# Attention ahead of two expert layers: set-up copies on another engine, weight chunks spread over more steps, four weight rests after the attention

## What was changed

Four table copies go from VectorE to ScalarE, and TensorE's step 0 waits for them (`tables_put`). TensorE's warming products wait for one table fewer, and GpSimd clears only the padding of `k_pad`. The router's weights are loaded after the third batch's k, r and v. The first expert's chunks are loaded at the steps of `LOAD_AT` and rounded at those of `HI_AT`; the rests of the first four are made at steps 3, 5, 7 and 9, and the other four after the attention, once the first window's low halves exist. The first window's zeros are written in two halves at steps 3 and 4 with a semaphore of their own. Row 15 is scaled a step earlier, and the rows of the group before the last two are scaled ahead of the last steps' logits. Two new semaphores, `tables_put` and `first_filled`, are not shown.

```diff
@@ -476,9 +478,11 @@
             else:
                 eng.wait_ge(out1_tiles, BT * (s // SLICES + 1))
 
-        HI_AT = (1, 2, 3, 4, 5, 6, 7, 8)
-        LO_AT = (2, 3, 4, 5, 6, 7, 8, 9)
-        FILL_AT = 6
+        LOAD_AT = (0, 0, 2, 5, 8, 9, 10, 11)
+        HI_AT = (2, 4, 6, 8, 11, 13, 15, 17)
+        LO_AT = (3, 5, 7, 9)
+        FILL_AT = (3, 4)
+        consts_due = []
 
 
         ROUTE_AT = ((5, 6, 7, 8), (9, 10, 11, 12), (13, 14, 15, 16), (17, 18, 19, 19), (21, 21, 22, 22))
@@ -488,7 +492,7 @@
         SCALE_IN, STORE_AFTER = {}, {}
         for (first, n), (_, _, _, shares) in zip(GROUPS, ROUTE_AT):
             for b in range(n):
-                step = shares + 1 + (b if shares + n < STEPS else b // 2)
+                step = min(shares + 1 + b, STEPS - 2) if shares + n < STEPS else shares + 1 + b // 2
                 SCALE_IN.setdefault(step, []).append(first + b)
                 STORE_AFTER.setdefault(min(step + 1, STEPS - 1), []).append(first + b)
         for i in range(STEPS - B, STEPS):
@@ -528,10 +532,6 @@
             sp.dma_start(bonus_u[:], u.rearrange("h d -> (h d)").partition_broadcast(P)).then_inc(u_in, 16)
             sp.dma_start(r_in[:, 1, :, 0:D], rows_in(r, 0, 1)).then_inc(loaded[1], 16)
             sp.dma_start(heads(v_in[:, 1, :]), rows_in(v, 0, 1)).then_inc(loaded[1], 16)
-            sp.dma_start(router[:, :, 0:E], w_gate.rearrange("(c p) e -> p c e", p=P),
-                         allow_slow_non_contiguous=True).then_inc(router_in, 16)
-            sp.dma_start(router[:, :, E:2 * E], w_output_gate.rearrange("(c p) e -> p c e", p=P),
-                         allow_slow_non_contiguous=True).then_inc(router_in, 16)
 
             def load_chunk(e, f):
                 land = raw[:, f % RAW, :]
@@ -546,9 +546,17 @@
                 sp.dma_start(x_sorted[bass.ds(row, W), :].rearrange("(t p) n -> p t n", p=WP),
                              zeros[0:WP, :].unsqueeze(1).to_broadcast([WP, WT, ROW])).then_inc(filled, 16)
 
-            for b in range(2, B):
-                load_qkv(0, b)
-                load_chunk(0, b - 2)
+            def fill_first(half):
+                sp.dma_start(x_sorted[half * W // 2:(half + 1) * W // 2, :].rearrange("(t p) n -> p t n", p=WP),
+                             zeros[0:WP, :].unsqueeze(1).to_broadcast([WP, WT // 2, ROW])).then_inc(first_filled, 16)
+
+            load_qkv(0, 2)
+            sp.dma_start(router[:, :, 0:E], w_gate.rearrange("(c p) e -> p c e", p=P),
+                         allow_slow_non_contiguous=True).then_inc(router_in, 16)
+            sp.dma_start(router[:, :, E:2 * E], w_output_gate.rearrange("(c p) e -> p c e", p=P),
+                         allow_slow_non_contiguous=True).then_inc(router_in, 16)
+            load_qkv(0, 3)
+            load_chunk(0, 0)
             for c in range(1, CH):
                 for b in range(B):
                     i = B * (c - 1) + b
@@ -556,13 +564,13 @@
                     sp.wait_ge(bonus_done, i + 1)
                     sp.wait_ge(y_mm, i + 1)
                     load_qkv(c, b)
-                    if i + 2 >= RAW and i + 2 < FC1:
-                        sp.wait_ge(w_split, i + 3 - RAW)
-                    if i + 2 < FC1:
-                        load_chunk(0, i + 2)
-                    if i == FILL_AT:
+                    for f in range(1, FC1):
+                        if i == LOAD_AT[f]:
+                            wait(sp, w_split, f + 1 - RAW)
+                            load_chunk(0, f)
+                    if i in FILL_AT:
                         sp.wait_ge(zeros_made, 1)
-                        fill(0)
+                        fill_first(FILL_AT.index(i))
             sp.wait_ge(x_stored, 16 * STEPS)
             load_first_rows(sp, 0)
             sp.wait_ge(tables_made, 1)
@@ -591,7 +599,7 @@
 
             def next_rows(j):
                 row = sp.value_load(window_row[0:1, bass.ds(j, 1)], min_val=0, max_val=E * REGION - W)
-                turned_due, put_due, filled_due = sp.to_reg(KC * j), sp.to_reg(16 * j), sp.to_reg(16 * j + 16)
+                turned_due, put_due, filled_due = sp.to_reg(KC * j), sp.to_reg(16 * j), sp.to_reg(16 * j)
                 sp.wait_ge(xs_turned, turned_due)
                 sp.wait_ge(filled, filled_due)
                 sp.wait_ge(tokens_put, put_due)
@@ -657,7 +665,7 @@
             pool.iota(region_i[:], pattern=[[REGION, E]], base=0, channel_multiplier=0).then_inc(route_iotas, 1)
             pool.iota(edge_i[:], pattern=[[W, E]], base=0, channel_multiplier=0).then_inc(route_iotas, 1)
             pool.iota(window_i[:], pattern=[[1, WINP]], base=0, channel_multiplier=0).then_inc(route_iotas, 1)
-            pool.memset(k_pad[:], 0.0).then_inc(pads_clear, 1)
+            pool.memset(k_pad[:, :, :, D:HALF], 0.0).then_inc(pads_clear, 1)
             pool.wait_ge(pads_clear, 1)
 
             def lo_chunk(j, f):
@@ -712,9 +720,12 @@
             for i in range(2, STEPS):
                 attention_step(i)
                 if i == min(STORE_AFTER):
-                    pool.wait_ge(filled, 16)
+                    pool.wait_ge(first_filled, 16 * len(FILL_AT))
                 for n in STORE_AFTER.get(i, ()):
                     store_rows(n)
+            pool.wait_ge(x_lo_made, KC)
+            for f in range(len(LO_AT), FC1):
+                lo_chunk(0, f)
 
             def combine(s):
                 gate = gate_number(s)
@@ -833,6 +844,7 @@
             settle()
             for keep in keep_by.values():
                 done(dve.memset(keep[:, :, 0:1], 0.0))
+            consts_due.append(steps[0])
             dve.wait_ge(clears_made, 2)
 
             step = 2
@@ -969,18 +981,13 @@
             dve.tensor_tensor(w128[:], z[:, :, P:P + 1].rearrange("p q o -> p (q o)"),
                               z[:, :, P:P + 1].rearrange("p q o -> p (q o)"), ALU.mult).then_inc(w128_made, 1)
             dve.memset(bank[5][:, 0:PAIRS * D], 0.0).then_inc(clears_made, 1)
-            dve.wait_ge(tables_cast, 4)
-            done(dve.tensor_copy(seen[0:1, :], region_f[0:1, :]))
-            done(dve.tensor_copy(rank_p, rank_w[:]))
-            done(dve.tensor_copy(keep_p, flat(keep_by[B][:])))
-            settle()
-            done(dve.tensor_copy(seen_p, seen[:]))
-            settle()
             for i in range(STEPS):
                 attention_step(i)
                 attention_rows(i)
                 for g, (search_at, choose_at, place_at, shares_at) in enumerate(ROUTE_AT):
                     if i == search_at:
+                        if g == 0:
+                            dve.wait_ge(tables_put, 4)
                         search(g)
                     if i == choose_at:
                         choose(g)
@@ -1200,6 +1207,14 @@
             act_e.wait_ge(scaled, 1)
             act_e.copy(pow_k[:].rearrange("p h d -> p (h d)"), bank[4][:]).then_inc(pow_copied, 1)
             turn_copies(0)
+            act_e.wait_ge(tables_cast, 4)
+            act_e.wait_ge(clears_made, 4)
+            act_e.wait_ge(route_step, consts_due[0])
+            act_e.copy(seen[0:1, :], region_f[0:1, :]).then_inc(tables_put, 1)
+            act_e.copy(rank_p, rank_w[:]).then_inc(tables_put, 1)
+            act_e.copy(keep_p, flat(keep_by[B][:])).then_inc(tables_put, 1)
+            act_e.wait_ge(tables_put, 3)
+            act_e.copy(seen_p, seen[:]).then_inc(tables_put, 1)
             act_e.wait_ge(w128_made, 1)
             for i in range(STEPS):
                 if i >= 2:
@@ -1221,11 +1236,10 @@
                 for i in range(first, first + n):
                     scale_rows(i)
 
+            for n in SCALE_IN[STEPS]:
+                scale_rows(n)
             logits_copy(STEPS - 2)
-            late = SCALE_IN[STEPS]
-            scale_rows(late[0])
             x_steps(STEPS - 1)
-            scale_rows(late[1])
             exps(len(GROUPS) - 2)
             logits_copy(STEPS - 1)
             scale_group(len(GROUPS) - 2)
@@ -1384,7 +1398,7 @@
                 for _ in range(count):
                     pe.matmul(spare[:, 0:P], ident[:], ident[:], start=True, stop=True, skip_group_check=True)
 
-            pe.wait_ge(setup_step, 2)
+            pe.wait_ge(setup_step, 1)
             stay_warm(WARM_TABLES, bank[7])
             pe.wait_ge(z_ready, 2)
             for q in range(PAIRS):
@@ -1484,6 +1498,7 @@
                 pe.wait_ge(loaded[b], landed(c, b))
                 if i == 0:
                     pe.wait_ge(clears_made, 4)
+                    pe.wait_ge(tables_put, 4)
                 if c < CH - 1:
                     wait(pe, ranks_read, sum(at < i for at in RANKS_AT))
                     for h in range(H):
```

More of the change, by code:

```diff
@@ L286, in build @@
         tables_cast = sem("tables_cast")
+        tables_put = sem("tables_put")
+        first_filled = sem("first_filled")
         turned = sem("turned")
```

## What the kernel has to compute

```python
# r, k, v: (4, 8, 768, 48); w, u: (8, 48); N = 3072 tokens of D = 384
for t in range(S):                                   # decaying state, one per batch and head
    cur = einsum('bhd,bhe->bhde', u[None] * k[:, :, t], v[:, :, t])
    y[:, :, t] = einsum('bhd,bhde->bhe', r[:, :, t], state + cur)
    state = w[None, :, :, None] * state + einsum('bhd,bhe->bhde', k[:, :, t], v[:, :, t])
x = y.transpose(0, 2, 1, 3).reshape(N, D)
logits = x @ w_gate                                  # 8 experts, the best one for each token
e_idx = argmax(logits, axis=1); gate_w = softmax(logits)[e_idx]
eom = sigmoid(x @ w_output_gate)
for e in range(8):                                   # w1: (8, 384, 1024), w2: (8, 1024, 384)
    m = e_idx == e
    out[m] = gate_w[m] * eom[m, e] * (maximum(x[m] @ w1[e], 0) @ w2[e])
g = out @ w_ff_gate                                  # then a dense layer of width 1536
return (silu(g) * (out @ w_ff_val)) @ w_ff_out
```

## The kernel as it stood

| what | before |
|---|---|
| time of the profiled execution | 818.56 us |
| its span | 816.7 us |
| granted TensorE clock, mean | 0.992 |
| TensorE busy | 796.0 us (97%) |
| VectorE / ScalarE / GpSimd busy | 462.5 / 361.8 / 508.9 us |
| one weight rest on GpSimd (`w_lo`, L665) | 1846 ns, 64 of them |
| one weight rounding on ScalarE (`w_hi`, L1174) | 829 ns, 64 of them |
| start of the first expert product (L1524) | 152.68 us |

### One profiled run, no edit

One profiled execution on the slowest core, in us unless ns is written; L12 is line 12 of the kernel. 1 busy time (PEld: TensorE's weight loads), 2 busy tenths in 40 slices (PEclk: granted clock), 3 DMA queues, 4 the chain that ended last, 5 costly groups with the idle time before them and its releaser, 6 DMA issues.

```text
span 816.7 us, 18466 instructions
## 1 busy us (share of the span) xinstructions
PE 796.0 (97%) x6780; PEld 720.3 (88%) x6780; DVE 462.5 (57%) x803; ACT 361.8 (44%) x718; POOL 508.9 (62%) x460
## 2 busy tenths in 40 slices
PE   7999998989999999999999999999999999999996
PEld 6888887989999999999888889988888998888896
DVE  8878887422222222245777768277767827776730
ACT  3544554234434443346444445354444535444431
POOL 6987776045555545564766654888665488866554
PEclk9999998999999999999999999999999999999999
DMA  8987662647546655542122211322221132221111
GB/s 172 213 196 159 149 149 89 175 127 179 140 131 183 164 137 151 147 121 35 59 64 75 67 59 59 125 79 91 72 60 59 59 126 85 91 67 59 59 40 67
DMA packets 166383, 88.61 MB, mean 108 GB/s; under 512 B 87589, under 2 KB 164005, under 8 KB 166309
## 3 DMA queue, kind: packets, MB, share of 16 engines
q1 hardware_dynamic: 163016, 77.83, 36.9%
q0 software_dynamic: 3072, 9.45, 3.1%
q10 hardware_dynamic: 221, 0.32, 0.1%
HBM read 72.99 MB, written 14.59 MB: 107 GB/s over the span
## 4 chain that ended last, share of the span: by engine, by line
PE 91%; DVE 2%; DMA 2%; issue 2%; SPq 1%; POOL 1%; ACT 0%; POOLq 0%
PE bank L1524 9%; PE bank L1526 9%; PE bank L1525 9%; PE y_banks L1582 5%; PE y_banks L1584 5%; PE y_banks L1583 5%; PE s_banks L1524 4%; PE s_banks L1525 4%; PE s_banks L1526 4%; PE bank L1582 4%; PE bank L1583 4%; PE bank L1584 4%; PE y_banks L1500 3%; PE s_banks L1461 3%; PE s_banks L1582 2%; PE s_banks L1584 2%
## 5 line engine op out<-in xcount | busy, mean ns | idle before, releaser
L665 POOL TENSOR_TENSOR w_lo<-raw,w_hi 128x768 fp32r<-128x768 f32 x64 | 118.1, 1846 | 117.5 <-ACT w_hi L1174 117.5
L1051 DVE SCALAR_TENSOR_TENSOR h_lo<-bank,h_hi 128x416 fp32r<-128x416 f32 x64 | 37.9, 592 | 142.9 <-ACT h_hi L1244 142.9
L748 POOL TENSOR_TENSOR wg_lo<-comb,wg_hi 128x512 fp32r<-128x512 f32 x36 | 50.5, 1402 | 79.4 <-ACT wg_hi L1266 79.4
L1244 ACT ACTIVATE h_hi<-bank 128x416 fp32r<-128x416 f32 x64 | 33.1, 518 | 130.6 <-PE bank L1526 130.6
L1524 PE MATMUL bank<-xT_hi,w_hi 128*128 (+1 forms) x192 | 68.0, 354 | 0.0
L1526 PE MATMUL bank<-xT_hi,w_lo 128*128 (+1 forms) x192 | 67.9, 354 | 0.0
L1525 PE MATMUL bank<-xT_lo,w_hi 128*128 (+1 forms) x192 | 67.6, 352 | 0.0
L1582 PE MATMUL y_banks<-xc,wg_hi 128*128 128x512 f32 x168 | 66.2, 394 | 0.1
L1584 PE MATMUL y_banks<-xc,wg_lo 128*128 128x512 f32 x168 | 66.0, 393 | 0.0
L1583 PE MATMUL y_banks<-xc,wg_hi 128*128 128x512 f32 x168 | 65.9, 393 | 0.0
L753 POOL TENSOR_TENSOR wg_lo<-raw_f,wg_hi 128x1152 fp32r<-128x1152 f32 x12 | 32.6, 2714 | 49.2 <-ACT wg_hi L1271 49.2
(11 more groups left out here) (260 smaller groups left out, 2296.7 us busy)
## 6 DMA issues: line engine op xcount, KB each, us to landing
raw<-in_moe_w_dram SPq DMA_DIRECT2D x128, 192.0 KB, 3.1
raw_f<-in_moe_w_val_dram SPq DMA_DIRECT2D x36, 192.0 KB, 2.6
raw_f<-in_moe_w_gate_dram SPq DMA_DIRECT2D x36, 192.0 KB, 2.8
raw_f<-in_moe_w_out_dram SPq DMA_DIRECT2D x36, 192.0 KB, 3.1
raw_f<-in_moe_w_out_dram SPq DMA_DIRECT2D x12, 576.0 KB, 4.0
x_sorted<-zeros SPq DMA_DIRECT2D x8, 625.6 KB
k_in<-in_k_dram SPq DMA_DIRECT2D x24, 192.0 KB, 3.3
r_in<-in_r_dram SPq DMA_DIRECT2D x24, 192.0 KB, 3.2
```

The costliest lines, as they stand in the source:

```text
L665: pool.tensor_tensor(w_lo[:, f, :], raw[:, f % RAW, 0:WC], w_hi[:, f, :].bitcast(F32), ALU.subtract).then_inc(w_split, 1)
L748: pool.tensor_tensor(wg_lo[s % 2][:, GATES * P:WG], flat(comb[:]), wg_hi[s % 2][:, GATES * P:WG].bitcast(F32), ALU.subtract).then_inc(f_lo ...
L1051: dve.scalar_tensor_tensor(h_lo[:, f % 4, :], bank[f % 2][:, 0:W], 0.0, h_hi[:, f % 4, :].bitcast(F32), ALU.max, ALU.subtract).then_inc(h_ ...
```

## On the chip

The kernel needs nearly the same time, 0.39% more.

The changed kernel took 821.79 us (median of 21 runs, 818.81 to 825.54), the kernel before 818.64 us (21 runs beside them): ratio 1.0039, 95% interval 1.0024 to 1.0053. The profiled execution took 823.78 us.

A forecast was written before the change was run, and what follows sets the result against it. TensorE, busy 97% of the span, was taken as the bound, nearly all in unchanged products behind the attention. Terms: -0.35 - 0.8 - 0.8 + 1.2 = -0.75 us, or 818.5 us; range 815.0 to 821.5 us.

The forecast's parts named there:

- The hand-over: From attention to first expert window: late rests hold chunk loads, next window's rows issued near 163 instead of 160.18 us.
- Its term for the loss, 1.2 us: At the hand-over: TensorE waits longer for the next window's rows, partly offset by fewer queued chunks; 1.2 us lost.
- The gains of the attention: Three gains counted before the expert products: beginning 0.35 us, steps 8 to 10 0.8 us, end of attention 0.8 us.
- Beginning: Start of the kernel: small table and mask copies moved from VectorE to ScalarE take about 0.35 us off.
- Steps 8 to 10: Attention steps where TensorE once stands 0.91 us: moving the zeros may free this or only move it; 0.8 us counted.
- End of attention: Last four stores, where GpSimd waits 0.66 us: two late rows scaled ahead of the logits end it perhaps 0.8 us earlier.
- The rival named in the prediction: Hand-over and middle steps: rows the full 2.8 us later, stall only moves; about 821.8 us, no chance of its own given.

## Looking back

### Why the prediction was wrong

**The main cause.** The change made the kernel 0.39% slower (818.64 to 821.79 us) because four weight rests (GpSimd's subtractions that give the low part of a weight chunk) were moved behind the attention. The loads of the next expert's chunks wait for these rests, and SyncE issues the rows of the next expert window behind these loads. So TensorE stood 4.90 us for the rows instead of 2.57 us, and worked at the low clock for longer behind the wait. With the rests put back and all else changed the ratio to the kernel before was 0.9992 (0.9974 to 1.0011); with the rests moved and nothing else changed it was 1.0077 (1.0052 to 1.0101). With the rests left late but the rows issued ahead of the chunks it was 0.9948 (0.9930 to 0.9965), below the kernel before.

**The hand-over was seen and taken too small.** The prediction had the path right: rests from about 153.5 us, one chunk load for each, rows issued near 163 us instead of 160.18 us, TensorE already standing for these rows. It measured like that: relative to the first expert product the rows were issued 2.75 us later (10.25 instead of 7.50 us), against the 2.8 us that it foresaw. Its term for the loss, 1.2 us, failed in two steps.

- It let the rows make up 1.6 us of the delay, because fewer chunks would be in the queue. They landed 6.75 us after their issue instead of 7.18 us, 0.4 us made up, and came 2.32 us later; in a second pair of traces they came 1.89 us later.
- It left out the clock. Behind the wait the granted clock was 0.50 of full speed, the level of 1.2 GHz, from 168.7 to 172.0 us before and from 170.8 to 177.6 us after; there products followed each other every 0.35 us instead of every 0.19 us. The Trainium skill, "TensorE: Matmul & The Clock Gate", section "What's actually happening", says that the throttled state is the default and activity releases it. The changed kernel's trace agrees: the clock was 1.00 while TensorE was busy, 0.50 from the end of the wait, and 1.00 again behind more products. Between TensorE's first two turns (transposes) of the rows the longer low stretch cost 1.12 us against the kernel before, and 0.63 us in the second pair. With 16 idle products put into the wait these two turns were 3.84 us apart instead of 6.51 us, and the ratio went from 1.0039 to 1.0002.

Together the term of 1.2 us measured 3.44 us in one pair of traces and 2.52 us in the other. That is the whole loss of 3.15 us, within what the traces scatter.

**The gains of the attention did not show.** The sum had 1.95 us for an earlier mask, a freed stall in steps 8 to 10 and a shorter end. With the rests put back all of these were in the kernel, and the ratio was 0.9992, that is 0.6 us, with an interval from 2.1 us faster to 0.9 us slower.

- Beginning: counted 0.35 us for small copies that went from VectorE to ScalarE, with VectorE's decay table ending at 6.58 us either way. The first mask did start earlier, by 1.10 us (11.42 to 10.32 us) and 0.56 us in the second pair, but the decay table itself ended at 6.02 us, and in the second trace of the kernel before the mask waited for TensorE's scores, not for the copies. Little of that was left in the first traces: the output of step 4 came at 32.63 us against 32.70 us, as GpSimd's scaling of k had waited 4.6 us for loads of v, against 0.4 us before. In the second pair the changed kernel was 1.97 us ahead there, more than the start gave, since the kernel before took 21.64 us from the output of step 0 to that of step 4, against 19.48 us in its first trace. These steps scatter by more than the start is worth.
- Steps 8 to 10: counted 0.8 us for a stall of 0.91 us. From the output of step 8 to that of step 10 it took 10.83 and 12.21 us in two traces of the kernel before, and 12.42 and 11.93 us in two of the changed one. So moving the zeros shows no gain there. A long wait in these steps is that of GpSimd's first scattered row, without a semaphore: 1.82 and 3.19 us before, 4.09 and 3.73 us after.
- End of attention: counted 0.8 us for a wait of 0.66 us for a scaled row before the last four stores. That wait was 2.03 us (for VectorE's slot numbers) and 1.08 us in the two traces of the changed kernel. From the last output to the first expert product it took 19.30 and 19.14 us before, 19.93 and 18.98 us after, so no shorter end is shown.

**The rival named in the prediction came close, in part by luck.** It had the rows the full 2.8 us late and nothing gained but 0.35 us, at 821.8 us; measured were 821.79 us. But it counted from 819.34 us, the median of three runs, and 21 runs of the kernel before gave 818.64 us. As a loss it was 2.45 us, and 3.15 us were measured; it had no cost of the clock. The time stayed within 0.5%, to which the prediction gave 0.81, but the range ended at 821.5 us, below a rival that the prediction itself had priced. (Its forecast of 818.5 us is 818.59 us by its own sum.)

**What stays open.** With the rests moved alone the loss was 5.2 us by the medians and 6.3 us by the ratio, of which the hand-over accounts for 2.96 us in its trace. The rest lies ahead of the first product, where two traces of one kernel differ by 4.17 us (152.68 and 156.85 us), so one trace can't show its cause; six runs, all of 824.57 us or more, say that it is there. What starts the low clock at one time or another is open too: behind a wait of 3.14 us, with the rests put back, the first two turns were as far apart (6.46 us) as behind one of 4.90 us.

### What to carry to other kernels

Before work is put off to an engine's idle time, follow the semaphore that it raises: here the put-off rests freed landing buffers, and the one engine that issues transfers stood for them with the urgent transfer behind the others. Put the transfer that ends a wait ahead of those that only refill buffers; that alone was worth 0.9% of the changed kernel (1.0039 to 0.9948). And price a wait of TensorE with the slow products behind it: against turns 3.79 us apart at the full clock, the low clock cost 1.6 to 2.7 us behind waits of 2.57 to 4.97 us in six traces.

### What the hardware showed that was not expected

Half of the earlier start, and nearly all of it in the second pair of traces (0.48 of 0.56 us), came with a smaller clear on GpSimd. VectorE, before (start, duration, operation):

```profile
1.42 1.05 DVE L822 TENSOR_SCALAR before<-causal 128x128 f32<-128x128 int32 x1
```

after:

```profile
1.42 0.41 DVE L833 TENSOR_SCALAR before<-causal 128x128 f32<-128x128 int32 x1
```

Nothing in this instruction was changed. GpSimd's clear of `k_pad` beside it ran from 1.38 us for 1.02 us before and for 0.38 us after, and VectorE's instruction ended 0.07 us behind the clear in both. All eight traces show it: 1.05 us beside the large clear in three, 0.41 us beside the small one in five. VectorE's instruction took as long as a clear of another buffer on another engine, and all of VectorE's table work behind it moved by 0.5 to 0.6 us. The Trainium skill, "SBUF — State Buffer", section "SBUF: two separate sides", says that GpSimd and some kinds of VectorE operation take a shared port pair as an exclusive lock, which the one that starts first holds for its whole instruction. These traces agree with that (the clear starts 0.04 us ahead), though no run here varied the clear alone, and none shows whether this VectorE operation is of such a kind.
